# A fused attention and two-MLP kernel: the ramp's order of work, one more probability buffer, and the splitting of w_out

### What is the reference?

```python
# q, k, v: (4, 8, 576, 64), float32
mask = (rel >= 0) & (rel < 64)                    # rel = i - j
attn = softmax(where(mask, q @ k.T / sqrt(64), -1e9))
x = concat_heads(attn @ v)                        # (4, 576, 512)
h = relu(x @ w_in)                                # w_in (512, 1024)
c = sum over 3 taps of conv_w[k] * h shifted by k - 1   # along the sequence
x = (h * sigmoid(c)) @ w_out                      # w_out (1024, 512)
h = relu(x @ w_in2); u, v = h[..., :512], h[..., 512:]
v_s = w_spatial @ layernorm(v) + b_spatial
out = (u * v_s) @ w_out2
```

### Which lines change?

- Order on TensorE in the ramp: transposes of double 0 now stand ahead of the scores of double 3, and the scores of double 4 ahead of the values of double 1. The scores' banks are dealt out anew: double 2 uses the bank of double 0, double 3 the one of double 1.
- Double 2 has its own probability buffer, laid over `h_pad`; its normalisation moves from GpSimd to VectorE. The maxima, copies and low parts on VectorE are reordered.
- GpSimd takes the high parts of the first two pieces of w_in from ScalarE, and all low parts of w_out from VectorE, with the high parts of its last three tiles from ScalarE. In chunk 0 the padding columns are no longer rewritten.
- The loads of v for windows 2 to 4 and of w_in's second half are issued at once, ahead of the wait for the second scores.

```diff
@@ -118,6 +118,7 @@
         h_pad = carve(tmp, 0, 3, GW + 2)
+        prob_third = h_pad[:, 0:2, 2:GW + 2].rearrange("p c (i n) -> p c i n", n=P)
         conv = carve(tmp, 3 * (GW + 2), 4, GW)
@@ -189,6 +190,9 @@
         split_hi_in = sem("split_hi_in")
+        first_hi_in = sem("first_hi_in")
+        last_hi_out = sem("last_hi_out")
+        last_lo_out = sem("last_lo_out")
         split_hi_out = sem("split_hi_out")
@@ -200,9 +204,9 @@
         exp_done = sem("exp_done")
-        exp_half = sem("exp_half")
         denom_done = sem("denom_done")
         recip_done = sem("recip_done")
+        prob_early = sem("prob_early")
         prob_done = sem("prob_done")
@@ -266,8 +270,16 @@
         def score_view(n):
-            return dense[:, 2 * n - 2:2 * n, :] if n in (1, 2) else score
+            return dense[:, 0:2, :] if n in (1, 3) else score
+        def prob_halves(n):
+            return prob_third if n == 2 else prob[:, n % 2, :, :].rearrange("p (c i) n -> p c i n", c=2)
+        def recip_halves(n):
+            each = recip[:, n % RING, :].rearrange("p (c i) -> p c i", c=2)
+            return each.unsqueeze(3).to_broadcast([P, 2, HEADS // 2, P])
@@ -359,13 +371,13 @@
             load_steps(0, 6, NB, qk_last)
+            load_v(2)
+            load_v(3)
+            sp.dma_start(raw_in[:, :, F // 2:F], w_in_t[:, :, F // 2:F]).then_inc(in_loaded[1], 16)
+            load_v(4)
             sp.dma_start(taps[:, :], conv_w).then_inc(taps_loaded, 16)
...
             load_steps(1, 0, 3, qk_third[0])
-            load_v(2)
-            load_v(3)
-            load_v(4)
-            sp.dma_start(raw_in[:, :, F // 2:F], w_in_t[:, :, F // 2:F]).then_inc(in_loaded[1], 16)
@@ -441,7 +453,7 @@
-                free = {1: 0, 2: 0, 3: 1}.get(n, n)
+                free = {1: 0, 2: 1, 3: 2, 4: 3}.get(n, n)
                 if later(free):
@@ -474,10 +486,13 @@
                     pe.wait_ge(prob_t_done, n)
-                pe.wait_ge(prob_done, n + 1)
+                if n in (0, 2):
+                    pe.wait_ge(prob_early, n // 2 + 1)
+                else:
+                    pe.wait_ge(prob_done, 1 if n == 1 else n - 1)
                 for i in range(HEADS):
-                    last = nc.tensor.transpose(pt_ps[:, i // 4, i % 4 * P:(i % 4 + 1) * P], prob[:, n % 2, i, :],
-                                               ident[:, :])
+                    last = nc.tensor.transpose(pt_ps[:, i // 4, i % 4 * P:(i % 4 + 1) * P],
+                                               prob_halves(n)[:, i // 4, i % 4, :], ident[:, :])
                 last.then_inc(trans_done, 1)
@@ -490,9 +505,6 @@
                     pe.wait_ge(x_lo, n)
-                else:
-                    pe.wait_ge(exp_half, 1)
                 pe.wait_ge(prob_t_done, n + 1)
@@ -521,9 +533,9 @@
                         pe.wait_ge(x2_kept, KT * (c - 1) + f + 2)
-                    elif f == 0:
-                        pe.wait_ge(exp_done, 3)
+                    elif f == 1:
+                        pe.wait_ge(exp_done, 4)
                     last = product(up_bank(f)[:, 0:W], lambda a, t: win[a][:, t, f * P:(f + 1) * P],
@@ -534,7 +546,10 @@
-                        pe.wait_ge(split_lo_out, t + 1)
+                        if t < OUT_A:
+                            pe.wait_ge(split_lo_out, t + 1)
+                        else:
+                            pe.wait_ge(last_lo_out, t - OUT_A + 1)
@@ -556,13 +571,13 @@
             scores(2)
+            transposes(0)
             scores(3)
-            transposes(0)
             values(0)
             transposes(1)
+            scores(4)
             values(1)
             transposes(2)
-            scores(4)
             values(2)
@@ -686,15 +701,14 @@
-                if later(n - 1):
-                    act.wait_ge(trans_done, n - 1)
+                read = {2: 0, 3: 2, 4: 1}.get(n, n - 1)
+                if later(read):
+                    act.wait_ge(trans_done, read)
                 act.wait_ge(bias_done, n + 1)
-                for i in [*range(4, HEADS), *range(4)]:
-                    last = nc.scalar.activation(prob[:, n % 2, i, :], score_tile(n, i), ACT.Exp,
+                for i in range(HEADS):
+                    last = nc.scalar.activation(prob_halves(n)[:, i // 4, i % 4, :], score_tile(n, i), ACT.Exp,
                                                 bias=bias[:, n % RING, i:i + 1], scale=SCALE,
                                                 accum_out=denom[:, n % RING, i:i + 1])
-                    if n == 2 and i == HEADS - 1:
-                        last.then_inc(exp_half, 1)
                 last.then_inc(exp_done, 1)
@@ -711,7 +725,7 @@
-                act.wait_ge(out_loaded[0 if t < OUT_A else 1], 16)
+                act.wait_ge(out_loaded[0], 16)
                 nc.scalar.activation(wout[0][:, t, :], raw_out(t), ACT.Copy).then_inc(split_hi_out, 1)
@@ -754,18 +768,18 @@
                         gate_high(c, f - 2)
-                    if c == 0 and 3 <= f < 7:
-                        split_out(f - 3)
+                    if c == 0 and 2 <= f < 2 + OUT_A:
+                        split_out(f - 2)
...
             exponentials(1)
-            split_in(0)
-            split_in(1)
             exponentials(2)
             x_high(0)
+            for i in range(2, 4):
+                split_in(i)
             exponentials(3)
             x_high(1)
-            for i in range(2, 6):
+            for i in range(4, 6):
                 split_in(i)
@@ -782,9 +796,6 @@
                         gate_high(c, FT - 1)
-                    if n == RAMP:
-                        for t in range(4, FT):
-                            split_out(t)
             up(NC - 1)
@@ -921,12 +932,6 @@
                                 ).then_inc(prob_t_done, 1)
-            def out_low(t):
-                dve.wait_ge(split_hi_out, t + 1)
-                vec.tensor_tensor(wout[1][:, t, :], raw_out(t), wout[0][:, t, :].bitcast(F32), ALU.subtract
-                                  ).then_inc(split_lo_out, 1)
@@ -961,8 +966,6 @@
                         gate_low(c, f - 2)
-                    if c == 0 and f in (6, 7):
-                        out_low(f - 6)
@@ -978,25 +981,28 @@
             vec.memset(mask[:, :], 0.0).then_inc(blank, 1)
+            def normalise_early(n):
+                dve.wait_ge(recip_done, n + 1)
+                vec.tensor_tensor(prob_halves(n), prob_halves(n), recip_halves(n), ALU.mult).then_inc(prob_early, 1)
             softmax_maximum(0)
...
             reciprocals(0)
-            dve.wait_ge(recip_done, 1)
-            vec.tensor_tensor(prob[:, 0, :, :], prob[:, 0, :, :],
-                              recip[:, 0, :].unsqueeze(2).to_broadcast([P, HEADS, P]), ALU.mult).then_inc(prob_done, 1)
+            normalise_early(0)
             softmax_maximum(2)
...
             softmax_maximum(3)
+            copy_transposed(1)
             reciprocals(2)
+            normalise_early(2)
             x_low(0)
-            copy_transposed(1)
+            copy_transposed(2)
             reciprocals(3)
             x_low(1)
-            copy_transposed(2)
+            x_low(2)
             softmax_maximum(4)
-            x_low(2)
             copy_transposed(3)
@@ -1015,16 +1021,10 @@
                         keep_x2(c, 2)
-                    if n == RAMP:
-                        out_low(2)
-                        out_low(3)
                     if n + 2 < DOUBLES:
...
                         gate_low(c, FT - 1)
-                    if n == RAMP:
-                        for t in range(4, FT):
-                            out_low(t)
                 keep_x2(c, KT - 1)
@@ -1193,7 +1193,7 @@
             pl.memset(h_pad[:, :, 0:2], 0.0).then_inc(zero_cols, 1)
-            pl.memset(carry[:, :, :], 0.0).then_inc(carry_in, 3)
+            pl.memset(carry[:, :, :], 0.0).then_inc(carry_in, FT)
@@ -1202,11 +1202,31 @@
+            def in_high(i):
+                pool.wait_ge(in_loaded[0], 16)
+                pl.tensor_copy(in_piece(win[0], i), in_piece(raw_in, i)).then_inc(first_hi_in, 1)
             def in_low(i):
-                pool.wait_ge(split_hi_in, i + 1)
+                if i < 2:
+                    pool.wait_ge(first_hi_in, i + 1)
+                else:
+                    pool.wait_ge(split_hi_in, i - 1)
                 pl.tensor_tensor(in_piece(win[1], i), in_piece(raw_in, i), in_piece(win[0], i).bitcast(F32),
                                  ALU.subtract).then_inc(split_lo_in, 1)
+            def out_low(t):
+                if t < OUT_A:
+                    pool.wait_ge(split_hi_out, t + 1)
+                else:
+                    pool.wait_ge(out_loaded[1], 16)
+                    pl.tensor_copy(wout[0][:, t, :], raw_out(t)).then_inc(last_hi_out, 1)
+                    pool.wait_ge(last_hi_out, t - OUT_A + 1)
+                pl.tensor_tensor(wout[1][:, t, :], raw_out(t), wout[0][:, t, :].bitcast(F32), ALU.subtract
```

(20 more changed lines are left out.)

### What did one profiled run look like?

How to read it: one execution, slowest core, us unless ns; L and a number is a source line. 1 busy time by engine, 2 the same in 40 slices (tenths; PEclk the granted TensorE clock), 3 DMA queues, 4 the chain that set the end, 5 groups by cost and what they waited for, 6 DMA issues and landing times.

```text
span 503.9 us, 9327 instructions
## 1 busy us (share of the span) xinstructions
PE 480.2 (95%) x3776; PEld 434.6 (86%) x3776; DVE 270.6 (54%) x481; ACT 250.8 (50%) x657; POOL 87.4 (17%) x152
## 2 busy tenths in 40 slices
PE   4699599999999999999999999999999999999997
PEld 3589489888888888888899989989998999989997
DVE  2569975598548956497349644834054503550030
ACT  3679854686439835586058474335213621261212
POOL 2482133041312232142012110000000100010000
PEclk9689989999999999999999999999999999999999
DMA  8941144002330312001500600001000010002002
GB/s 326 392 123 61 43 132 184 1 1 65 126 105 1 105 43 85 1 0 46 186 2 1 202 0 1 0 1 63 32 2 2 27 68 1 0 1 95 1 0 96
DMA packets 13439, 33.03 MB, mean 66 GB/s; under 512 B 1362, under 2 KB 1362, under 8 KB 13396
## 3 DMA queue, kind: packets, MB, share of 16 engines
q1 hardware_dynamic: 13396, 32.43, 18.6%
HBM read 27.71 MB, written 4.72 MB: 64 GB/s over the span
## 4 chain that ended last, share of the span: by engine, by line
PE 83%; ACT 6%; DVE 5%; DMA 2%; issue 1%; POOL 1%; SPq 1%; POOLq 0%; ACTq 0%; DVEq 0%
PE dense L430 44%; PE pt_ps L430 9%; PE score L430 8%; PE pt_ps L641 6%; PE score L641 6%; PE dense L501 4%; PE pt_ps L479 4%; PE score L465 2%; DMA qk<-qk_steps 2%; ACT vp L693 1%; DVE wr L928 1%; POOL ident L1275 1%; PE score L452 1%; DVE negmax L894 1%; DVE qk L1080 1%
## 5 line engine op out<-in xcount | busy, mean ns | idle before, releaser
L430 PE MATMUL dense<-xr,wr 128*128 128x512 f32 (+2 forms) x480 | 101.2, 371 | 0.7 <-DVE xr L913 0.7
L430 PE MATMUL dense<-ar,wr 128*128 128x512 f32 (+2 forms) x456 | 99.6, 374 | 1.3 <-DVE wr L928 1.3
L430 PEld LDWEIGHTS dense<-xr,wr 128*128 128x128 f32 x480 | 87.8, 188 | 13.3 <-DVE xr L913 0.9
L430 PEld LDWEIGHTS dense<-ar,wr 128*128 128x128 f32 x456 | 82.3, 188 | 12.8 <-DVE wr L928 1.9
L951 DVE SCALAR_TENSOR_TENSOR tmp<-tmp,taps 128x512 f32<-128x512 f32 (+2 forms) x80 | 57.0, 713 | 23.8 <-ACT tmp L743 22.3
L1202 POOL TENSOR_TENSOR vp<-vp,recip 128x1024 f32<-128x1024 f32 x17 | 32.6, 1917 | 102.4 <-DVE recip L907 102.4
L693 ACT ACTIVATE vp<-score,bias 128x128 f32<-128x128 f32 x128 | 45.0, 382 | 10.4 <-DVE bias L898 9.1
L430 PE MATMUL dense<-wr,xr 128*128 128x512 f32 x216 | 49.7, 390 | 0.0
L430 PEld LDWEIGHTS dense<-wr,xr 128*128 128x128 f32 x216 | 40.4, 188 | 8.2
L735 ACT ACTIVATE tmp<-dense 128x512 f32<-128x512 f32 (+2 forms) x40 | 22.0, 549 | 33.1 <-PE dense L430 33.1
L1275 POOL TENSOR_TENSOR ident<-ident,minus_half 128x1 f32<-128x1 f32 x18 | 9.9, 548 | 151.6 <-DVE ident L1070 151.6
(11 more groups left out here) (105 smaller groups left out, 705.3 us busy)
## 6 DMA issues: line engine op xcount, KB each, us to landing
vp<-v_rows SPq DMA_DIRECT2D x32, 256.0 KB, 3.7
qk<-qk_steps SPq DMA_DIRECT2D x10, 768.0 KB, 4.5
out_t<-vp SPq DMA_DIRECT2D x16, 288.0 KB, 2.1
x2keep<-w_in SPq DMA_DIRECT2D x2, 1024.0 KB, 9.1
qk<-w_in SPq DMA_DIRECT2D x1, 2048.0 KB, 8.0
qk<-qk_steps SPq DMA_DIRECT2D x3, 512.0 KB, 5.0
x2keep<-w_out SPq DMA_DIRECT2D x1, 1280.0 KB, 13.3
vp<-w_spatial_t SPq DMA_DIRECT2D x1, 1152.0 KB
```

Source lines behind the costliest of these rows:

```text
L430: last = mm(dst, stationary(a, t), moving(c, t), start=(t == 0 and n == 0), stop=(t == of - 1 and n == 2))
```

### How fast was the old version?

| what | value |
|---|---|
| timed runs, us | 501.2, 502.85, 507.13 (median 502.85) |
| profiled execution, span of the page, us | 503.9 |
| TensorE matmul busy | 480.2 us, 95% |
| VectorE, ScalarE, GpSimd busy | 270.6 us (54%), 250.8 us (50%), 87.4 us (17%) |
| TensorE busy, of 0 to 40 us | 5.0, 4.1, 8.5 and 9.2 us of each 10 |
| TensorE busy, of 40 to 80 us | 10.0, 7.1, 7.7 and 9.6 us of each 10 |
| granted clock, of 0 to 40 us | 1.00, 0.77, 0.55, 1.00 |
| granted clock, of 40 to 80 us | 1.00, 1.00, 0.83, 1.00 |
| mean granted clock of the span | 0.983 |

### What was expected?

TensorE was taken as busy almost without a gap from about 75 us, ScalarE as pacing chunk 0's gates; ramp and gates summed to +0.8 us (clock low) or -3.3 (high), middle -1.3, so 501.5 us, range 498 to 505.

### Faster or slower?

Change in run time: +2.2%.

| | before | after |
|---|---|---|
| median, us | 504.63 (4 runs, 501.2 to 507.13) | 514.86 (4 runs, 512.85 to 516.35) |
| ratio, 95% interval | | 1.0224 (1.0189 to 1.0258) |
| profiled execution: span (its time), us | 503.9 | 513.4 (515.17) |
| mean granted clock | 0.983 | 0.976 |

A forecast was written before the change was run, and what follows sets the result against it.

The forecast's parts named there:

- the term for the gates: Gates of chunk 0: one more high part on ScalarE +0.5 us, two low parts off VectorE -0.8, four others hardly pay.
- The case in which it would end slower: Clock falls again and GpSimd, with 11 more operations among the carries, holds up relus or w_out's load: about 506 us; slower by over 1% 0.07.
- TensorE's wait of 3.86 us: Wait on the exponentials in chunk 0: claimed to stay at 3.86 us, with the clock drop behind it.
- The ramp: Start of the kernel: first transposes about 2.3 us earlier, mostly given back on VectorE; dense start 33.8 or 29.5, before 33.05.
- the low case: Ramp, if the clock still falls: dense products start at about 33.8 us, 0.7 later; about equally likely as the other.
- The clock as a switch between two cases: Ramp: TensorE's clock either falls again or shorter idle stretches keep it high; dense start 33.8 or 29.5 us, about equally likely.
- The high case: Ramp, if shorter idle stretches keep the clock high: dense products start at 29.5 us, 3.5 earlier; about equally likely.
- The late exponentials of double 4: Before ScalarE's first relu in chunk 0: they end some 4 us after the dense start instead of 2.5.
- The sum: Whole kernel: +0.8 us with the clock low in the ramp, -3.3 with it high, middle -1.3, so 501.5 us.

### Why was the prediction wrong?

It forecast 501.5 us, a gain of 1.3 us on the 502.85 known then; the kernel went from 504.63 to 514.86, a ratio of 1.0224 (1.0189 to 1.0258).

**The main cause of the outcome** is that w_out's low parts, moved from VectorE to GpSimd, hold VectorE up from there. Each GpSimd subtraction reads SBUF for 1.3 to 1.65 us, and the gate product, with two SBUF inputs, that VectorE issues meanwhile ends only 0.41 to 0.43 us behind it: it takes up to 1.65 us instead of 0.55, and a round of the gates up to 3.2 us instead of 2.45. With w_out's splitting alone put back the kernel took 508.59 us instead of 514.86, that is 6.3 us of the 10.2. Eight extra GpSimd subtractions in the kernel before, whose output nobody reads, cost about 7 us by themselves (511.4 us against 504.27), and eight memsets of about the same length in their place about 1 us (505.5 us).

- *The step that failed* is the term for the gates: "VectorE loses two low parts ahead of the next maximum (-0.8), and the four low parts ... no longer delay the following one". The prediction took the moved work off VectorE's queue and charged nothing for where it went. It held that ScalarE sets the pace of the gates and put their stage at about nothing (+0.5 for one more high part, -0.8, and at most -0.4). Measured from the first relu of chunk 0 to the scores that wait for the next exponentials, this stage grew by 6.5 us (26.7 to 33.2). ScalarE did set the pace before the change, with the chain of work on it alone from 37.5 to 51.0 us; after it the chain lay on VectorE alone from 40.2 to 67.5 us. In the kernel before, only two of the eight low parts lay in VectorE's queue inside the pacing loop; after it all eight ran beside it.
- *The case in which it would end slower* (about 506 us) named GpSimd, but as a queue in which the carries or the w_out load stand behind added work. For the changed kernel that was the wrong mechanism and too small. ScalarE never waited for GpSimd there; between 38 and 66 us it waited 7.5 us for VectorE. Such a wait did arise, once and for 3.9 us, when w_out's splitting was moved in the old ramp, where the padding copies stand in GpSimd's queue (511.86 us).
- *TensorE's wait of 3.86 us for the exponentials of double 5, ahead of the scores of double 6, would stay.* It grew to 8.94 us. In both kernels the maximum that it hangs on stands in VectorE's queue behind the taps of all eight tiles; it came at 66.13 us instead of 56.44.
- *The ramp.* The dense products were put at 33.8 us with the clock low and at 29.5 with it high; they started at 34.16. That this is near the low case is in part luck: the clock was not as low as before, and other terms were off. The first transposes came 1.3 us earlier (14.49 against 15.83), where 2.3 had been put. The wait of VectorE's normalisation and low part ahead of the second values was seen rightly, but the normalisation was priced at 1.22 us; those of doubles 0 and 2 took 2.14 and 2.01 beside GpSimd's subtractions, as the gate products did. With w_out's splitting put back and the new ramp kept, the kernel took 508.59 us against 504.27 of the runs beside it, 0.8% more.
- *The clock as a switch between two cases.* The high case had been given half the chance, and 4.1 us lay between the two. In the changed kernel the granted clock was 0.66 from 10 to 20 us and 0.83 from 20 to 30, against 0.77 and 0.55 before: higher in the second stretch, and the dense products started 1.1 us later all the same. Low parts placed ahead of the normalisation and the copy, with w_out's splitting back and the maximum of double 4 early, gave 505.39 us, ratio 1.0016 (0.9989 to 1.0044), and a dense start at 31.11 us at a granted clock of 1.00. That shorter idle stretches would keep the clock high was the author's estimate, and the runs did not show it: with the old ramp TensorE idled 3.94 us (extra subtractions), 4.24 (the kernel before), 4.56 (w_out's splitting alone) and 4.69 (memsets) ahead of the fourth scores, and the clock from 20 to 30 us was 0.51, 0.55, 1.00 and 1.00.
- *The late exponentials of double 4.* From the dense start to the first relu some 4 us were forecast and 4.6 measured (2.6 before). This step held. The relu moved by 3.2 us, where the terms give 2.2 with the clock low (0.7 for the dense start and 1.5 for the exponentials).
- *The sum.* The terms do not give it. With the clock low they are +0.7, +1.5, +0.5 and -0.8, so +1.9, or +1.5 if the 0.4 us of waiting is gained as well; +0.8 was put. With the clock high the start's -3.5 in place of +0.7 gives -2.3 to -2.7; -3.3 was put. Added up rightly the forecast would have been 502.3 to 502.7 us, which changes nothing in the outcome.

The sign stood in the profile of the kernel before, at 36 to 41 us, where GpSimd normalises double 4 while VectorE works on the first taps:

```profile
36.44 1.90 POOL L1202 TENSOR_TENSOR vp<-vp,recip 128x1024 f32<-128x1024 f32 x1 [0.34 <-DVE recip L907]
36.98 3.62 DVE L951 SCALAR_TENSOR_TENSOR tmp<-tmp,taps 128x384 f32<-128x384 f32 x4 [0.62 <-ACT tmp L743]
```

Four such operations take 2.5 us at their median of 0.62; here they take 3.62, and the longest of the sixteen of chunk 0 takes 1.78.

### What carries over to other kernels?

Here the work moved from VectorE to GpSimd was not gone from VectorE, because it read SBUF (8 subtractions cost about 7 us, 8 memsets about 1). As an estimate from these traces, charge up to most of a GpSimd operation's length (1.1 us of 1.3 to 1.65) for every VectorE operation with two SBUF inputs that it meets, above all when the two meet again and again (four of the eight gate products of chunk 0 took 1.64 to 1.65 us instead of 0.55). Look in the profile for the longest of a group against its median, with GpSimd's timeline beside it, before trusting its idle time. VectorE's copies from PSUM kept their 1.21 to 1.23 us beside GpSimd's subtractions; that such work costs less where VectorE reads PSUM or idles is an estimate from this, and no run tried it. Put the operation that frees a tile TensorE waits for (here the one PSUM tile of the values) ahead of those that only prepare the next step: with the low parts moved ahead in that way, and one maximum made earlier, the kernel with the new ramp and w_out's old splitting went from 508.59 to 505.39 us.

### What did the runs show of the hardware?

- The gate product and the normalisation, each with two SBUF inputs, took up to 1.65 us instead of 0.55 and up to 2.14 instead of 1.22 while GpSimd subtracted from SBUF; beside GpSimd's memsets the product kept its 0.55.
- The hold goes both ways. GpSimd's cast of 128x512 takes 0.61 us alone; issued at 13.21 us, beside VectorE's normalisation of 12.21 to 14.35, it takes 1.61.
- VectorE operations that read one input from PSUM kept their lengths in the kernels before and after: the 128x512 subtraction with `dense` as an input took 0.64 to 0.69 us, and the copy of 128x1024 from PSUM 1.21 to 1.23, also while GpSimd read SBUF (0.69 and 1.21 in the kernel after at 33.28 and 35.85, beside four subtractions from 32.16 to 37.16).
- Two SBUF inputs are not the only case. VectorE's multiplication of a 128x8 SBUF tile by a constant has one SBUF input. It is 0.17 us elsewhere, and took 0.99 in the kernel before (31.41 to 32.40) and 0.80 after (35.13 to 35.93), each time until one of GpSimd's subtractions ended (32.37 and 35.91). The 128x8 reciprocal, also with one SBUF input, kept its 0.20 us beside them (at 22.04 after the change). Which operations with one SBUF input are held was not tested.
- The clock in the old ramp differs between profiled executions of the same ramp code. From 20 to 30 us it was granted at 0.55 in the kernel before and 0.51 with the extra subtractions (dense start 33.05 and 34.04 us), and at 1.00 with the extra memsets and with w_out's splitting alone (30.55 and 30.19). That is up to 3.9 us at the dense start with no change in the ramp. So the 3.2 us lost in the ramp, read from one profile of each kernel, would have been another number beside another execution of the kernel before.
